# The leaky slope of the first units and of block 21, moved from VectorE into ScalarE's copy out of PSUM

## The edit

ScalarE's copy out of PSUM becomes an activation with the function `Prelu` and `alpha=SLOPE`, for the two banks of a unit and, in leaky steps, for block 21. It signals the semaphore that the slope pass signalled. VectorE's slope passes for these are gone, and TensorE waits for the same activation before it writes the bank again. The slope of the other three blocks of a step stays on VectorE.

```diff
@@ ScalarE @@
             def unit_pre(i, j):
...
-                nc.scalar.copy(e[:, 2 * (i % 2) + j, 0:N0], unit_bank(i, j)).then_inc(pre0, 1)
+                nc.scalar.activation(e[:, 2 * (i % 2) + j, 0:N0], unit_bank(i, j), ACT.Prelu, alpha=SLOPE).then_inc(leaky0, 1)
             def unit_split(i):
-                sc.wait_ge(leaky0, i + 1)
+                sc.wait_ge(leaky0, 2 * i + 2)
...
                 if s < LEAKY_STEPS:
-                    nc.scalar.copy(e[:, 3, cols(s)], h).then_inc(pre21, 1)
+                    nc.scalar.activation(e[:, 3, cols(s)], h, ACT.Prelu, alpha=SLOPE).then_inc(leaky21, 1)
@@ VectorE @@
-            def unit_leaky(i):
-                h = unit_blocks(e, i)
-                ve.wait_ge(pre0, 2 * i + 2)
-                nc.vector.scalar_tensor_tensor(out=h, in0=h, scalar=SLOPE, in1=h, op0=ALU.mult, op1=ALU.max).then_inc(leaky0, 1)
-            def leaky_21(s):
-                h = e[:, 3, cols(s)]
-                ve.wait_ge(pre21, s + 1)
-                nc.vector.scalar_tensor_tensor(out=h, in0=h, scalar=SLOPE, in1=h, op0=ALU.mult, op1=ALU.max).then_inc(leaky21, 1)
...
                 if before >= LEAKY_STEPS:
                     act_w(before)
-                elif before >= 0:
-                    leaky_21(before)
...
             for i in range(UNITS):
-                unit_leaky(i)
                 unit_extra(i)
@@ TensorE @@
-                    pe.wait_ge(pre0, 2 * i - 2)
+                    pe.wait_ge(leaky0, 2 * i - 2)
...
-                    pe.wait_ge(pre0, 2 * (UNITS - 1 + s))
+                    pe.wait_ge(leaky0, 2 * (UNITS - 1 + s))
                 elif s - 2 < LEAKY_STEPS:
-                    pe.wait_ge(pre21, s - 1)
+                    pe.wait_ge(leaky21, s - 1)
...
-                    pe.wait_ge(pre0, 2 * UNITS)
+                    pe.wait_ge(leaky0, 2 * UNITS)
```

More of the change, by code:

```diff
@@ L189, in bass_gated_scan__leaky_mlp__elu_mlp @@
         up1_done, up2_done, down0_done = sem("up1_done"), sem("up2_done"), sem("down0_done")
-        pre0, leaky0, hi0_ready, g0_ready = sem("pre0"), sem("leaky0"), sem("hi0_ready"), sem("g0_ready")
+        leaky0, hi0_ready, g0_ready = sem("leaky0"), sem("hi0_ready"), sem("g0_ready")
         forget1_ready = sem("forget1_ready")
@@ L217, in bass_gated_scan__leaky_mlp__elu_mlp @@
         leaky11, leaky_w, leaky21 = sem("leaky11"), sem("leaky_w"), sem("leaky21")
-        pre21 = sem("pre21")
         exp11, exp_w, exp21 = sem("exp11"), sem("exp_w"), sem("exp21")
```

## The program it belongs to

```python
sig = 1.0 / (1.0 + np.exp(-f_logit))
f = lower_bound + (1.0 - lower_bound) * sig
for t in range(S):
    h = f[:, t] * h + (1.0 - f[:, t]) * x[:, t]
    y[:, t] = h
h = y @ w_in                                  # 256 -> 2048
x = np.maximum(0.01 * h, h) @ w_out           # 2048 -> 256
h = x @ w_in2
g = np.where(h > 0.0, h, np.exp(np.minimum(h, 0.0)) - 1.0)
return g @ w_out2
```

## Where the time went without the edit

| | |
|---|---|
| median of 3 runs | 1026.64 us (1026.28 to 1026.7) |
| span of the profiled execution | 1023.5 us |
| TensorE (PE) busy | 1013.6 us, 99% |
| VectorE (DVE) busy | 860.6 us, 84% |
| ScalarE (ACT) busy | 615.2 us, 60% |
| GpSimd (POOL) busy | 54.9 us, 5% |
| chain that ended last | PE 95%, DVE 3%, ACT 1%, issue 1% |

### One profiled run, no edit

The page is one execution under the profiler, slowest core; times in us unless marked ns, Lnnn a source line. Parts: engine busy times, 40 slices in busy tenths (PEclk is TensorE's granted clock), DMA queues, the critical chain, the costliest instruction groups (busy, mean ns, idle before and its releaser), DMA issues.

```text
span 1023.5 us, 12494 instructions
## 1 busy us (share of the span) xinstructions
PE 1013.6 (99%) x4374; PEld 817.9 (80%) x4374; DVE 860.6 (84%) x1122; ACT 615.2 (60%) x949; POOL 54.9 (5%) x69
## 2 busy tenths in 40 slices
PE   9999999999999999999999999999999999999998
PEld 5888788788788788878888888888888888888886
DVE  7798888888788788889889888888888888888785
ACT  5655545545545644556676767666666767666664
POOL 0242110000000000022300000000000000000000
PEclk9999999999999999999999999999999999999999
DMA  5403100200300200103130110020011011001001
GB/s 199 146 21 103 60 1 6 118 1 1 123 1 1 90 34 1 58 14 103 42 114 1 42 39 1 1 82 1 1 42 42 1 42 42 0 1 42 1 1 41
DMA packets 24830, 42.41 MB, mean 41 GB/s; under 512 B 2240, under 2 KB 13504, under 8 KB 24768
## 3 DMA queue, kind: packets, MB, share of 16 engines
q1 hardware_dynamic: 24192, 41.36, 11.7%
q10 hardware_dynamic: 576, 0.26, 0.1%
HBM read 29.16 MB, written 12.45 MB: 41 GB/s over the span
## 4 chain that ended last, share of the span: by engine, by line
PE 95%; DVE 3%; ACT 1%; issue 1%; ACTq 0%; DVEq 0%
PE y_ps L1073 17%; PE y_ps L1075 17%; PE y_ps L1074 17%; PE a_ps L1064 8%; PE a_ps L1066 8%; PE a_ps L1065 8%; PE c_ps L1064 4%; PE c_ps L1066 4%; PE c_ps L1065 4%; PE b_ps L1066 2%; PE b_ps L1064 2%; PE b_ps L1065 2%; PE a_ps L1095 1%; PE a_ps L1097 1%; PE a_ps L1096 1%
## 5 line engine op out<-in xcount | busy, mean ns | idle before, releaser
L1073 PE MATMUL y_ps<-g_hi,w_out_hi 128*128 128x512 f32 (+1 forms) x760 | 299.6, 394 | 2.7 <-DVE g_lo L865 1.2
L1075 PE MATMUL y_ps<-g_hi,w_out_lo 128*128 128x512 f32 (+1 forms) x760 | 298.1, 392 | 0.0
L1074 PE MATMUL y_ps<-g_lo,w_out_hi 128*128 128x512 f32 (+1 forms) x760 | 298.0, 392 | 0.0
L1073 PEld LDWEIGHTS y_ps<-g_hi,w_out_hi 128*128 128x128 f32 x760 | 142.8, 188 | 39.5 <-DVE g_lo L865 4.2
L1075 PEld LDWEIGHTS y_ps<-g_hi,w_out_lo 128*128 128x128 f32 x760 | 142.9, 188 | 32.4
L1074 PEld LDWEIGHTS y_ps<-g_lo,w_out_hi 128*128 128x128 f32 x760 | 142.9, 188 | 31.6
L523 ACT CAST g_hi<-e 128x1024 fp32r<-128x1024 f32 (+1 forms) x87 | 91.0, 1046 | 106.6 <-DVE e L846 105.3
L1064 PE MATMUL a_ps<-x_hi,w_in_hi 128*128 128x512 f32 (+1 forms) x352 | 138.6, 394 | 1.7 <-ACT c L463 1.3
L1066 PE MATMUL a_ps<-x_hi,w_in_lo 128*128 128x512 f32 (+1 forms) x352 | 138.5, 394 | 0.0
L1065 PE MATMUL a_ps<-x_lo,w_in_hi 128*128 128x512 f32 (+1 forms) x352 | 138.4, 393 | 0.0
L865 DVE TENSOR_TENSOR g_lo<-e,g_hi 128x1024 fp32r<-128x1024 f32 (+1 forms) x87 | 105.8, 1216 | 5.8 <-ACT g_hi L523 1.2
(11 more groups left out here) (110 smaller groups left out, 1529.1 us busy)
## 6 DMA issues: line engine op xcount, KB each, us to landing
f_in<-f_logitT SPq DMA_DIRECT2D x10, 512.0 KB, 4.8
x_in<-xT SPq DMA_DIRECT2D x10, 512.0 KB, 6.3
mid<-result SPq DMA_DIRECT2D x10, 512.0 KB, 3.5
x_in<-mid SPq DMA_DIRECT2D x5, 1024.0 KB, 5.1
outT<-result SPq DMA_DIRECT2D x9, 512.0 KB, 2.7
w_in_raw<-w_in SPq DMA_DIRECT2D x32, 128.0 KB, 2.6
result<-w_out SPq DMA_DIRECT2D x8, 256.0 KB, 4.3
w_out_raw<-w_out SPq DMA_DIRECT2D x8, 256.0 KB, 2.8
```

What stands on the lines that cost most here:

```text
L1073: nc.tensor.matmul(out, w_out_hi[:, p, at], hi, start=(p == 0 and j == 0), stop=False)
L1074: nc.tensor.matmul(out, w_out_hi[:, p, at], lo, start=False, stop=False)
L1075: last = nc.tensor.matmul(out, w_out_lo[:, p, at], hi, start=False, stop=(p == H - 1 and j == 1))
```

## Forecast, written ahead of the run

TensorE was taken to set the time, so only its 3.4 us of waiting in the first 125 us could be won; 1.9 us of that, with nothing from block 21, took 1026.6 to 1024.7 us, range 1023.2 to 1026.9.

## Timing with the edit

The kernel needs nearly the same time, 0.21% less.

The kernel after the change took 1025.27 us (median of 11 runs, 1023.47 to 1026.77), the kernel before 1027.09 us (11 runs, 1026.28 to 1028.55). The ratio is 0.9979, with a 95% interval of 0.9971 to 0.9988, so some 2.2 us less. A second comparison, on another chip, gave 0.9988 (0.9979 to 0.9997), some 1.2 us less. The gain is small and real; its size is known to about 1 us.

The account below looks back on a forecast made before the run.

Parts of the forecast that it names:

- TensorE sets the time, so dropped VectorE work counts only where TensorE waits for it: Leaky steps: TensorE busy 80.00 of 80.00 us, VectorE 67.44, ScalarE 41.84; a pass removed there frees an engine not waited for.
- some 47 us: VectorE time dropped: 16 passes of 1235 ns in the first pair and 40 of 685 ns on block 21.
- The wait for the first copy of a step (1.3 us) should vanish nearly all: First 125 us, line 463: ScalarE's copy follows the last unit's split; without the slope pass this chain runs 1.2 us sooner.
- Most of the wait for the unit's low part goes, the one for a step's low part stays: TensorE's waits for g_lo, first 125 us: most of a unit's 1.1 us goes; a step's 1.0 us may stay.
- Nothing from block 21's passes: Leaky steps: the 40 dropped block-21 passes on VectorE were counted as no gain in time.
- The activation costs ScalarE at most 20 ns a pass more than the copy: ScalarE out of PSUM, 480 columns: activation 573 ns, copy 553; some 2 us added in all, in slack.
- The way to a slower end, reloads of ScalarE's table around each Tanh: First pair: table reloads delay the copies that free banks; no gain and two stalls give 1029.0 us; slower had chance 0.07.
- my two main terms: TensorE's waits in the first 125 us: nearly all of 1.3 us for the first copy, most of 1.1 for a unit's g_lo.

## Afterwards

### Why the prediction was right, and where it was off

The change takes the leaky slope of the first pair's 16 units and of block 21 (40 steps) from VectorE and gives it to ScalarE's copy. I predicted 1024.7 us from 1026.6, a gain of 1.9. The measured ratio was 0.9979 (0.9971 to 0.9988), 1025.27 against 1027.09 us, and 0.9988 (0.9979 to 0.9997) in a second comparison.

**The main cause.** TensorE waited 1.07 us near 24 us for the low part of unit 1, the second unit. VectorE's slope pass of that unit (1.15 us) stood ahead of it, by way of ScalarE's high part, which waited 0.76 us for the slope pass. This one of the 56 dropped passes gave the largest part of the gain, and the only one above 0.1 us that the runs pin down: 0.9 of the 1.0 us gained there. After the change the matmul there starts 1.00 us sooner. With this one pass moved the kernel had ratio 0.9990 (0.9981 to 0.9999) and 0.2 us of the wait left; with units 3 to 15 moved instead 1.0003 (0.9993 to 1.0013) and the whole wait; with the pass of unit 1 doubled the wait grew to 2.3 us.

**TensorE sets the time, so dropped VectorE work counts only where TensorE waits for it.** Right: VectorE lost 41 us of busy time, and TensorE's list of waits changed in one large entry. (I had said some 47 us, the sum of the passes; 41 are counted, as successive passes overlap.)

**The wait for the first copy of a step (1.3 us) should vanish nearly all.** Wrong: it went from 1.26 to 1.24 us. This is the step that failed. I took it for the first step's first copy, behind the last unit's split, which waits for a slope pass. It is the second step's, and ahead of it in ScalarE's queue stand, in the kernel after:

```profile
99.86 1.02 ACT L565 COPY result<-y_ps 128x480 f32<-128x480 f32 x2 [2.94 <-PE y_ps L1061]
100.77 0.64 ACT L373 CAST w_in_hi<-w_in_raw 128x512 fp32r<-128x512 f32 x1
101.29 2.02 ACT L427 ACTIVATE f_in<-f_in 128x1024 f32<-128x1024 f32 x2
103.20 1.04 ACT L522 CAST g_hi<-e 128x1024 fp32r<-128x1024 f32 x1
104.13 0.60 ACT L493 ACTIVATE e<-a_ps 128x512 f32<-128x512 f32 x1
104.62 0.59 ACT L462 COPY c<-a_ps 128x512 f32<-128x512 f32 x1
```

(start us, us, line, operation.) ScalarE stands idle for 2.94 us until TensorE's last sums of the first pair are done, and then six kinds of work come at once. No slope pass of VectorE is among them. With the two Tanh passes (2.02 us) moved one step later the wait went, with the slope change (ratio 0.9960 and 0.9965) or without it (0.9978).

**Most of the wait for the unit's low part goes, the one for a step's low part stays.** Right: the first went from the list, the second went from 1.01 to 0.90 us. With block 21's passes alone dropped it was 0.90 us too, with the units' alone 1.01.

**Nothing from block 21's passes.** Not contradicted by time: alone they gave 0.9996 (0.9986 to 1.0005). By the traces they gave 0.1 us near 107 us, just named. And I had argued from TensorE's being busy for 80.00 of 80.00 us, which hides waits: between 120 and 560 us the weight loads waited 2.7 us for `g_lo` before and 1.7 us after, and 1.7 us with block 21's passes alone dropped. A few tenths of a us from there are possible and not shown. That argument would have failed outright for added work: forty passes of the same shape more cost 11.5 us (ratio 1.0112, 1.0097 to 1.0128).

**The activation costs ScalarE at most 20 ns a pass more than the copy.** Right. For 480 columns out of `a_ps` it is 570 ns against 553, for 512 columns 602 against 590; out of the two other banks it is 8 and 10 ns more. ScalarE's busy time as a whole did not rise by the 2 us that I added up but fell by 2.1, from 615.2 to 613.1 us. Kernel after, groups by shape from 20 to 560 us:

```profile
L493 ACT ACTIVATE e<-a_ps 128x512 f32<-128x512 f32 x40 | 24.1, 602 | 10.8 <-PE a_ps L1052 10.7
...
L407 ACT ACTIVATE e<-a_ps 128x480 f32<-128x480 f32 x14 | 8.0, 570 | 1.3 <-PE a_ps L1083 1.3
```

**The way to a slower end, reloads of ScalarE's table around each Tanh.** It did not happen. The whole execution has one table load, ahead of the first Tanh, as before the change:

```profile
L387 ACT ACT_TABLE_LOAD x1 | 1.3, 1283 | 2.6 <-issue 2.6
```

So in this program `Prelu`, `Tanh`, `Exp` and `Relu` run on one loaded table. The Trainium skill, "ScalarE: Activation LUTs", section "What ACT_TABLE_LOAD costs", gives about 1283 ns for the load; this trace agrees.

**The sum.** My 1.9 us was made of nearly 1.3 for the first copy and most of 1.1 for the unit. The lists of waits bear out 1.0 at unit 1 and 0.1 at the step's low part, 1.1 us. That is near the second measurement (1.2 us) and half of the first (2.2 us). One of my two main terms came to nothing, so the nearness of 1.9 to 2.2 is partly luck.

Two things that I had not thought of move single executions by as much as the gain. The first is the granted clock, the share of its full speed that TensorE is given. In a run where it falls to 0.50 near 108 us, TensorE loses some 1.6 us. Of the kernel before 25 of 71 runs had a mean of 0.998 or below, of the kernel after 14 of 22. The second is the pace of matmuls of 480 columns. In the units, the same 120 matmuls follow each other so, before and then after:

```profile
51.09 0.38 PE L1097 MATMUL b_ps<-x_hi,w_in_lo 128*128 128x480 f32 x1
77.22 0.38 PE L1097 MATMUL c_ps<-x_hi,w_in_lo 128*128 128x480 f32 x1
```

```profile
50.37 0.38 PE L1083 MATMUL b_ps<-x_hi,w_in_lo 128*128 128x480 f32 x1
76.77 0.38 PE L1083 MATMUL c_ps<-x_hi,w_in_lo 128*128 128x480 f32 x1
```

They take 26.13 us before and 26.40 after, 0.218 against 0.220 us a matmul, with no wait listed and a granted clock of 1.00. Over all units the slower pace costs some 0.7 us. A second stretch of 480 columns, about 530 to 600 us, comes at either pace as well, for some 0.6 us. The change alone doesn't set it: one and the same kernel, run twice (the change with the Tanh passes later), had the faster pace there once and the slower once. The profiled execution before had the faster pace in both stretches and the one after the slower in both, so the 1.0 us between their spans understates the gain. In the first stretch all eight traces of kernels with three or more units on ScalarE were slow, and two of the other six. Besides, 1.8 to 3.8 us of a run's time lie outside its span, and that part varies between runs of one kernel. Whether the change makes the slower pace or the fall of the clock likelier, and so gives back some of its gain, stays open.

### What to carry to other kernels

Where one engine is busy all the time, look up in order of time what stands in the queue ahead of each of its few waits; dropping one pass there gave some 0.9 of the 1.2 to 2.2 us that dropping 56 gave, and moving 2 us of other work out of the queue gave 2.3 us by itself. An engine's idle share is no slack for a pass at a given place: test it by adding a pass, too, since removing one can win nothing while adding one costs. When an engine counts as 100% busy, read the waits of its weight loads and the distance of its starts before saying that it waits for nothing. And where a gain is of the size of 1 us in 1000, look at what else differs between the two profiled executions before adding it up from them.

### What was new about the hardware

- Two waits of TensorE, 1.24 and 0.9 to 1.0 us, with three matmuls between them, are followed in some runs by some 3 us at a granted clock of 0.50, the 1.2 GHz level: matmuls of 512 columns start 0.43 us apart instead of 0.23. That costs 1.6 us. With the first of the waits removed and the second at 0.50 to 0.62 us, or with both removed, none of 26 runs showed a mean clock below 0.999. A single wait of 2.3 us near 24 us was followed by no fall in the one trace that has it.
- It comes in some runs of a kernel and not in others: of 71 runs of the kernel before, 25 had a mean granted clock of 0.998 or below. The Trainium skill, "TensorE: Matmul & The Clock Gate", section "What's actually happening", calls the clock's rise at a kernel's start variable from run to run. These runs show the same of a fall in the middle.
- Matmuls of 480 columns were started every 0.218 us or every 0.220 us, the same pace throughout a stretch of 60 us and more, at a granted clock of 1.00. In the units 10 of 14 traces had the slower pace, in the later stretch 5 of 14. What sets it is not known. The matmuls of 512 columns between 610 and 1000 us had one pace, 0.233 us, in all 14.
- A parametric ReLU out of PSUM took 8 to 17 ns longer than a plain copy, 1 to 3%.
- A matmul start that is held up by 0.1 to 0.2 us can be shown as busy time and not as a wait: with forty passes added TensorE counted 40.00 of 40.00 us busy while starts in it were 0.29 and 0.33 us apart instead of 0.23, and after the change one start came 0.45 us behind the last instead of 0.22, with no wait listed.
